# Attention steps beside a dense layer: the values product moved to the next step, ahead of the scores, and the dense units divided otherwise

### What does this kernel compute?

```python
def _attn_ref(q, k, v):
    k_sum = k.reshape(B, H, nb, block, D).max(axis=3)          # block 32
    v_sum = v.reshape(B, H, nb, block, D).mean(axis=3)
    scores_l = scale * q @ k^T, kept where |i - j| < 16
    scores_s = scale * q @ k_sum^T + log(32)
    a = softmax([scores_l, scores_s])
    return a @ [v, v_sum]

def _moe_ref(x, w1, w2, w3, w_out):                            # 1536 x 512, d_ff 768
    return maximum(maximum(x @ w1, x @ w2), x @ w3) @ w_out

def _moe2_ref(x, w_skip, w_gate, w1, w2):                      # 8 experts, 512 -> 1024 -> 512
    # tokens with x @ w_skip > 0: x + gate * relu(x @ w1[e]) @ w2[e], e = argmax(x @ w_gate)
```

### Which lines change?

The values product of step g, its split into x_hi and x_lo, and so the output bank's reading move to the start of step g+1, where the product stands directly ahead of the scores of step g+2. The units of a group are cut otherwise between the steps, which now have two parts (ahead of the turn of the probabilities, and behind it) in place of three, and the last down unit of a group runs in the first step of the next. The first group has cuts of its own. The rounding of weight piece 6 moves from unit 10 to unit 8, ahead of that of piece 4, and GpSimd normalises step 7 before it makes the low part of piece 7.

```diff
-        PARTS = (cut(0, 2, 4, 6), cut(6, 8, 10, 12), cut(12, 14, 16, 18), cut(18, 18, 19, 20))
+        CUTS = (2, 5, 8, 11, 14, 16, 19)
+        FIRST_CUTS = (0, 2, 4, 6, 9, 11, 14, 16, 19)
         def ffn_of(g):
-            return ((g - FIRST) // PPB, PARTS[(g - FIRST) % PPB]) if g >= FIRST else (0, NONE)
+            gr, i = (g - FIRST) // PPB, (g - FIRST) % PPB
+            if gr == 0:
+                a, b, c = FIRST_CUTS[2 * i:2 * i + 3]
+                return [(0, n) for n in range(a, b)], [(0, n) for n in range(b, c)]
+            if i == 0:
+                return [(gr - 1, n) for n in range(CUTS[-1], UNITS)], [(gr, n) for n in range(CUTS[0])]
+            a, b, c = CUTS[2 * i - 2:2 * i + 1]
+            return [(gr, n) for n in range(a, b)], [(gr, n) for n in range(b, c)]
+
+        LAST_UNITS = [(GROUPS - 2, n) for n in range(CUTS[-1], UNITS)]
-        HIGH_AT = {1: 4, 2: 5, 3: 6, 4: 7, 6: 8, 5: 9, 7: 10}
+        HIGH_AT = {1: 4, 2: 5, 3: 6, 6: 7, 4: 8, 5: 9, 7: 10}
...
 # TensorE
             def step(g):
                 if g in SUM_TURN:
                     turn_sums(SUM_TURN[g], g)
+                if g > FIRST:
+                    values(g - 1)
                 if g + 1 < STEPS:
                     scores(g + 1)
-                for n in parts[0]:
+                for gr, n in ahead:
                     unit(gr, n)
                 turn_probs(g)
-                for n in parts[1]:
-                    unit(gr, n)
-                values(g)
-                for n in parts[2]:
+                for gr, n in behind:
                     unit(gr, n)
...
             for g in range(FIRST, STEPS):
                 step(g)
+            values(STEPS - 1)
+            for gr, n in LAST_UNITS:
+                unit(gr, n)
...
 # ScalarE
             def step(g):
                 if g in SUM_TURN:
                     place_sums(SUM_TURN[g])
-                for n in parts[0]:
+                if g > FIRST:
+                    x_high(g - 1)
+                for gr, n in ahead:
                     unit(gr, n)
-                if not parts[0]:
-                    hidden_hi(gr, KF - 1)
                 if g + 1 < STEPS:
                     exps(g + 1)
                 turned_probs(g)
-                for n in parts[1]:
-                    unit(gr, n)
-                x_high(g)
-                for n in parts[2]:
+                for gr, n in behind:
                     unit(gr, n)
...
-                if gr == 0 and n in (10, 13):
+                if gr == 0 and n in (8, 13):
                     weights_high(KF + (n == 13))
-                if n == UPS and gr == GROUPS - 1:
+                if n == UPS:
                     hidden_hi(gr, KF - 1)
...
 # VectorE
             def step(g):
-                if not parts[0]:
-                    hidden_lo(gr, KF - 1)
+                if g > FIRST:
+                    x_low(g - 1)
                 if g + 1 < STEPS:
                     mask_max(g + 1)
-                for n in parts[0]:
+                for gr, n in ahead:
                     unit(gr, n)
                 if g in KEY_MAX:
                     key_max(KEY_MAX[g])
                 if g + 2 < STEPS:
                     place_keys(g + 2)
-                for n in parts[1]:
+                for gr, n in behind[:1]:
                     unit(gr, n)
                 if g + 1 < STEPS:
                     invert(g + 1)
-                x_low(g)
-                for n in parts[2]:
+                for gr, n in behind[1:]:
                     unit(gr, n)
...
 # GpSimd
-                if g == PPB + 2:
-                    weights_low(KF + 1)
                 if g + 1 < STEPS:
                     norm(g + 1)
-                if g == PPB + 1:
-                    weights_low(KF)
+                if g in (PPB + 1, PPB + 2):
+                    weights_low(KF + g - PPB - 1)
```

More of the change, by code:

```diff
@@ L387, in program @@
         ALL_UP, UP_FIRST, UP_REST = range(3 * KD), range(4), range(4, 3 * KD)
-        def cut(a, b, c, d):
-            return range(a, b), range(b, c), range(c, d)
-        PARTS = (cut(0, 2, 4, 6), cut(6, 8, 10, 12), cut(12, 14, 16, 18), cut(18, 18, 19, 20))
-        NONE = ((), (), ())
         FIRST = PPB
+        CUTS = (2, 5, 8, 11, 14, 16, 19)
+        FIRST_CUTS = (0, 2, 4, 6, 9, 11, 14, 16, 19)
         KEY_MAX = {2 * PPB + i: PPB + i for i in range(PPB)}
@@ L615, in step @@
             def step(g):
-                gr, parts = ffn_of(g)
+                ahead, behind = ffn_of(g)
                 if g in SUM_TURN:
                     turn_sums(SUM_TURN[g], g)
+                if g > FIRST:
+                    values(g - 1)
                 if g + 1 < STEPS:
                     scores(g + 1)
-                for n in parts[0]:
+                for gr, n in ahead:
                     unit(gr, n)
                 turn_probs(g)
-                for n in parts[1]:
-                    unit(gr, n)
-                values(g)
-                for n in parts[2]:
+                for gr, n in behind:
                     unit(gr, n)
@@ L1039, in _ @@
                 step(g)
+            x_high(STEPS - 1)
+            for gr, n in LAST_UNITS:
+                unit(gr, n)
             gr = GROUPS - 1
@@ L1412, in _ @@
                 step(g)
+            x_low(STEPS - 1)
+            for gr, n in LAST_UNITS:
+                unit(gr, n)
             early_choice()
```

### Where does the old version spend its time?

One profiled execution on the slowest core, in us unless ns is written; L12 is line 12 of the kernel. 1 busy time (PEld: TensorE's weight loads), 2 busy tenths in 40 slices (PEclk: granted clock), 3 DMA queues, 4 the chain that ended last, 5 costly groups with the idle time before them and its releaser, 6 DMA issues. The chain is left out here.

```text
span 479.3 us, 10384 instructions
## 1 busy us (share of the span) xinstructions
PE 452.5 (94%) x3478; PEld 391.9 (82%) x3479; DVE 223.3 (47%) x563; ACT 177.3 (37%) x462; POOL 74.0 (15%) x81
## 2 busy tenths in 40 slices
PE   1789899999999999999999999999999999999992
PEld 1589889997999899889989997878777777877772
DVE  5867844454344234424323574753222222274751
ACT  2785533443334333333322542222222222354540
POOL 0300732220000000100000000212111111111111
PEclk9999999999999999999999999999999999999998
DMA  8998132510300030020014612192110111116300
GB/s 268 326 303 263 52 107 61 202 48 28 116 29 29 29 116 29 30 104 1 1 44 154 244 53 81 31 370 69 36 38 32 40 44 44 39 44 249 142 0 2
DMA packets 20674, 46.70 MB, mean 97 GB/s; under 512 B 3756, under 2 KB 7468, under 8 KB 20640
## 3 DMA queue, kind: packets, MB, share of 16 engines
q1 hardware_dynamic: 18240, 39.99, 24.9%
q0 software_dynamic: 2400, 6.24, 4.0%
HBM read 37.89 MB, written 9.96 MB: 100 GB/s over the span
## 5 line engine op out<-in xcount | busy, mean ns | idle before, releaser
L668 PE MATMUL bank<-x_hi,w_hi 128*128 128x256 f32 x432 | 127.4, 295 | 2.8 <-DVE w_lo L1151 1.9
L668 PE MATMUL bank<-x_hi,w_lo 128*128 128x256 f32 x432 | 122.1, 283 | 0.0
L668 PE MATMUL bank<-x_lo,w_hi 128*128 128x256 f32 x432 | 122.1, 283 | 0.0
L668 PEld LDWEIGHTS bank<-x_hi,w_hi 128*128 128x128 f32 x432 | 82.4, 191 | 7.2 <-DVE w_lo L1151 2.5
L668 PEld LDWEIGHTS bank<-x_lo,w_hi 128*128 128x128 f32 x432 | 82.6, 191 | 0.0
L668 PEld LDWEIGHTS bank<-x_hi,w_lo 128*128 128x128 f32 x432 | 82.5, 191 | 0.0
L1622 POOL TENSOR_TENSOR probs<-probs,rowinv 128x480 f32<-128x480 f32 x24 | 23.7, 986 | 189.7 <-DVE rowinv L1136 189.7
L1354 DVE TENSOR_TENSOR u_lo<-bank,u_hi 128x512 fp32r<-128x512 f32 x28 | 19.4, 691 | 65.8 <-ACT u_hi L1003 65.8
L971 ACT COPY h_a<-bank 128x256 f32<-128x256 f32 x36 | 13.4, 373 | 85.4 <-PE bank L668 85.4
L1007 ACT ACTIVATE up<-bank 128x512 f32<-128x512 f32 x28 | 16.8, 599 | 76.2 <-PE bank L785 57.7
L1665 POOL DMA_INDIRECT rows<-x_rows,index_next x16 | 16.6, 1039 | 177.4 <-DVE index_next L1359 120.9
(11 more groups left out here) (240 smaller groups left out, 789.9 us busy)
## 6 DMA issues: line engine op xcount, KB each, us to landing
e_raw<-experts_dram SPq DMA_DIRECT2D x24, 512.0 KB, 7.7
w_raw<-ffn_w_dram SPq DMA_DIRECT2D x7, 768.0 KB, 13.6
v_w<-v_dram SPq DMA_DIRECT2D x24, 192.0 KB, 3.3
k_all<-k_all_dram SPq DMA_DIRECT2D x8, 400.0 KB, 4.8
q_t<-q_dram SPq DMA_DIRECT2D x24, 128.0 KB, 4.2
x_rows<-y_rows SPq DMA_DIRECT2D x12, 256.0 KB, 2.8
out_dram<-y_rows SPq DMA_DIRECT2D x12, 256.0 KB, 3.3
v_nat<-v_nat_dram SPq DMA_DIRECT2D x3, 512.0 KB, 8.0
```

The costliest lines, as they stand in the source:

```text
L668: mm = pe.matmul(ring_of(gr, n)[:, 0:GT], w_parts[a][:, f, (w * KD + k) * P:(w * KD + k + 1) * P], x_parts[c][:, gr % XS, k, :], start=i = ...
```

### What were the times without the change?

| quantity | before |
|---|---|
| time, median of 3 runs | 481.12 us (480.56 to 481.23) |
| time of the profiled execution | 481.13 us |
| span of its profile | 479.3 us |
| TensorE matmuls busy | 452.5 us (94%) |
| VectorE busy | 223.3 us (47%) |
| ScalarE busy | 177.3 us (37%) |
| GpSimd busy | 74.0 us (15%) |
| granted TensorE clock, mean | 0.996 of full speed |

### What did the forecast say?

TensorE was taken to set the time. Pairs save 3.4 us, less 0.4 and 1.4 given back, leaving 1.6; with 0.4 from the first group, 2.0 us: 481.1 to 479.1 us, range 477.4 to 480.8.

### What happened to the run time?

Change in run time: -0.84%.

The changed kernel takes 477.22 us (median of 4, 476.69 to 477.72) against 481.18 us for the kernel before beside it: a ratio of 0.9916 with a 95% interval of 0.9899 to 0.9933, 4.0 us less. Its profiled execution has a span of 475.4 us (before 479.3).

What follows compares the result with a forecast made beforehand.

Steps and rivals of the forecast that it cites:

- the pairing: Steps 5 to 22: values directly ahead of scores saves one way in and out on TensorE, 18 x 0.19 = 3.4 us less.
- small products that stand alone: Turns and gate products of finished rows, four of six alone in four groups: 16 x 0.09 = 1.4 us given back.
- the first group: Two of three waits for low weights shorten; with the GpSimd order, 0.4 us of 1.9 us won.
- scores and turn parted: Every fourth step: scores and the turn of the probabilities now stand alone, 5 x 0.09 = 0.4 us given back.
- a new wait at unit 12: First group: units 9 to 12 lose the pair between them, so a new wait there is likely; no separate size.
- counter-case: Late scalar work: TensorE waits about 0.7 us in five groups, first group's wait grows 1 us: 482.3 us; slower given 0.06.

### Why was the prediction right in direction and too small?

The forecast was 2.0 us less, 479.1 us with a range of 477.4 to 480.8; measured were 4.0 us less, 477.2 us, just below the range. The main cause of the gain is the pairing that the forecast named: the values product now stands directly ahead of the scores 18 times, at 0.19 us each, 3.4 us. Other terms failed: a wait of 1.2 us in the kernel before was left out of the sum, 0.7 us too much was set down for small products that stand alone, and the first group gained nothing where 0.4 us was forecast. All costs here are start distances, from one start on TensorE to the next; a group is the work on 256 tokens, and the mixed part is cut into five stretches, one from each group's first unit to the next one's.

- **Right: what a pair of values and scores is worth.** Said was 0.19 us for each of 18 pairs, 3.4 us, read from start distances: 0.09 us to come in from dense matmuls and 0.10 us to come out, paid once in place of twice. With a dense unit put between the two products in 14 of the 18 steps of the changed kernel, it took 479.8 us in place of 477.2, and the two stretches without any wait, with three parted pairs each, took 44.56 and 44.57 us in place of 44.00, 0.19 a pair. This is the main cause of the measured gain. Only in the first group was the price of three partings mostly swallowed, 0.16 us, as the waits there became shorter in sum (2.57 to 2.19 us); what the pairs are worth in that group is so worked out and not measured. The Trainium skill, TensorEngine Tiling (Array Packing), Key Properties, says that changing the tiling mode drains the engine. The trace fits as far as the way in goes: 0.21 us ahead of values and scores, which take part of the array, and 0.12 us, the bare pitch, ahead of turns, which take all of it or nearly (128 by 128 or 120). That the 0.09 us is such a drain is not shown. Nor is every change of shape seen: values (120 rows by 64 columns) and scores (64 by 64) differ in shape too, and scores behind values start no later than a dense unit does, 0.61 us.
- **Wrong: a wait left out of the sum.** In the kernel before TensorE stood idle 1.09 us in step 11: 0.20 us for the placed value sums and 0.89 us ahead of the values product, for the copy of the turned probabilities. Five small routing operations on VectorE delayed the mask of step 12, so the exponentials, and so that copy. The forecast counted waits of the first group alone and took none for this one, though the trace of before had it. With the routing operations moved two steps earlier in the kernel before, and nothing else, that stretch took 45.28 us in place of 46.23: 0.95 us (the median time fell by only 0.45, hardly clear of noise). The wait of 0.20 us went too with the change; in start distances it cost 0.27 (scores to turn 0.84 us in place of 0.57). Together 1.2 us.
- **Wrong in size: what is given back where small products stand alone.** Said was 1.4 us, 0.09 for each of 16 turns and gate products of finished rows that lost their neighbour. For turns it is nothing: with two more turns per group joined to a neighbour the groups stayed at 44.00 us and the kernel at 477.35. The forecast took it that a joined product saves the way out; a turn followed by another turn or by values pays it there all the same, 0.22 us to the next start and not 0.14. For the eight gate products the trace bears the term out: joined, 0.88 us to the scores, which is their 0.81 alone and the scores' way in, with nothing for the way out of 0.08 that they pay alone. That half, 0.7 us, was not tested by a run.
- **Wrong in count and size: scores and turn parted.** Said was 0.4 us given back, 0.09 for each of five steps in which the scores stood directly ahead of the turn of the probabilities. There are four such steps, as step 23 has no scores to make, and each gives back 0.05 us: joined, the turn took 0.06 us longer to the next start (0.41 in place of 0.35), so that of the scores' way out of 0.10 only 0.04 to 0.05 was saved. Together 0.2 us.
- **Wrong: the first group.** Said was 0.4 us won from 1.9 us of waits for low weights. They became 2.6 us (unit 15's 1.21 us went, unit 9's grew from 0.38 to 0.64, and unit 12 has a new one of 1.61), while one wait of 0.3 us for the hidden maximum went. In start distances, with the slower restart behind each wait (0.10 us, where no way out was due anyway), all waits behind unit 0 cost 3.2 us in either kernel: nothing won. The forecast saw a new wait at unit 12 and took it too small: with piece 6 rounded earlier, GpSimd made its low part (3.69 us from 45.6) beside VectorE's of piece 4, which took 3.00 us in place of 1.76, and unit 12 waited 1.61 us. With the rounding of piece 6 put back behind piece 4, and nothing else, unit 12 waited 0.38 us, but the scores and unit 15 then waited, and the kernel stayed at 477.1 us. The Trainium skill, SBUF — State Buffer, Who interferes with whom, has it that an operation of VectorE with two inputs in this memory and a reading operation of GpSimd exclude each other. The trace agrees: GpSimd ended at 49.27, and 1.76 us more make 51.03, where VectorE's operation, begun at 47.89, ended at 50.89; in the kernel before GpSimd ended at 53.88 and VectorE's operation, begun at 52.91, at 55.50.
- **Not needed: the counter-case.** It had TensorE wait 0.7 us in each of five groups for scalar work, and 1 us more in the first group. Scalar work was never late in the step that opens with the output unit: after group 0 TensorE is busy without a gap in all four stretches. The waits for low weights did grow, by 0.7 us, but the group as a whole lost nothing.

The sum with the measured terms: 3.4 for the pairs, 1.2 for the waits of step 11, nothing for the first group, less 0.7 for the gate products, and less 0.2 where scores and turn no longer adjoin. That is 3.7 us of the 3.75 that the five stretches show. The other 0.2 us of the 4.0 lie outside these stretches, where the order of the work is the same and where the length varies by itself: unit 0 of group 0 begins between 26.4 and 27.2 us in the six traces. GpSimd's new order of normalisation and last weights was not tried alone.

### What carries over to other kernels?

On an engine that never idles, count the switches between kinds of product, and price one from start distances on both sides of it: the way in and the way out are separate, and only a product that pays them can save them by a neighbour. Test that on a joined example as well as on a lone one before multiplying it, and count the places in the trace and not by the period of the steps. Then put every wait of the critical engine in the touched stretch into the sum, also one that occurs once: a reordering that adds distance between producer and consumer takes such waits away as a by-product.

### What did the runs show of the hardware?

- Of TensorE, at a granted clock of 1.00, the level of 2.4 GHz: going from dense matmuls (128 by 128) to values or scores costs 0.09 us, coming back 0.10 us; values to scores costs neither. A turn costs nothing going in and 0.08 us coming out, and it pays that also where another turn follows (0.22 us to the next start, alone 0.14).
- VectorE's subtraction on 128x1536 took 1.76 us alone, 2.59 and 3.00 us beside GpSimd's of the same size, which itself took 3.5 to 4.2 us. The placing of keys on VectorE (128x384) took 0.54 us alone and 3.65 us beside it. The profile shows this as a longer instruction and not as idle time.
- A wait inside a stream of dense matmuls costs more than the idle time shown. That is counted from the modelled end of a matmul, 0.28 us from its start, where the next would have started after 0.12; and behind the wait the second matmul comes 0.22 us after the first. The wait of 0.32 us at unit 3 put the unit 0.48 us off and cost 0.10 more behind it.
